# Unused expert slots between used ones instead of at the end

## The diff under test

The slots that may be unused are now 17, 19, 21, 23 and then 16, 18, 20. With n unused slots the first n of that list are taken. `spares_to` holds, for each slot, how many of the listed spares stand at or before it, and the tile number of a slot is its own number less the spares in use up to it. A spare slot has the same tile number as the slot before it, and by that it gets the row `DUMP`. The table has seven more VectorE instructions, and TensorE's branches stand at the seven listed slots.

```diff
--- before.py
+++ after.py
@@ -535,6 +535,8 @@
 ROW = D + 4
 COL_TOKEN, COL_FACTOR = D, D + 1
 SLOTS = TILES + E - 1
+SPARE_FIRST, SPARE_LAST = (17, 19, 21, 23), (16, 18, 20)
+SPARES = SPARE_FIRST + SPARE_LAST
 DUMP = E * REGION
 
 
@@ -601,7 +603,10 @@
         tile_mark = sb("tile_mark", [1, E, TILES - 1], F32)
         over = sb("over", [1, E, TILES - 1], F32)
         upto = sb("upto", [1, E, E], F32)
-        slot_no = sb("slot_no", [1, SLOTS, E], F32)
+        slot_no = sb("slot_no", [1, SLOTS], F32)
+        spares_to = sb("spares_to", [1, 2, SLOTS], F32)
+        tile_at = sb("tile_at", [1, SLOTS + 1], F32)
+        unused = sb("unused", [1, 2], F32)
         passed = sb("passed", [1, SLOTS, E], F32)
         weighed = sb("weighed", [1, SLOTS, E], F32)
         alternate = sb("alternate", [1, E], F32)
@@ -678,12 +683,13 @@
             g.iota(dump_u[:, :], [[1, 1]], base=DUMP, channel_multiplier=1).then_inc(consts, 1)
             g.iota(tile_mark[:, :, :], [[0, E], [P, TILES - 1]], base=P, channel_multiplier=0,
                    allow_small_or_imprecise_dtypes=True).then_inc(consts, 1)
-            g.iota(slot_no[:, :, :], [[1, SLOTS], [0, E]], base=0, channel_multiplier=0,
+            g.iota(slot_no[:, :], [[1, SLOTS]], base=0, channel_multiplier=0,
                    allow_small_or_imprecise_dtypes=True).then_inc(consts, 1)
+            g.memset(spares_to[:, :, :], 0.0).then_inc(consts, 1)
 
             g.memset(alternate[:, :], 1.0).then_inc(consts, 1)
             g.memset(upto[:, :, :], 1.0).then_inc(consts, 1)
-            pool.wait_ge(consts, 14)
+            pool.wait_ge(consts, 15)
             g.affine_select(out=before_b[:, :], in_=before_b[:, :], compare_op=ALU.is_gt, fill=0.0, base=0,
                             pattern=[[1, P]], channel_multiplier=-1).then_inc(consts, 1)
 
@@ -693,7 +699,11 @@
 
             g.iota(padding[:, COL_TOKEN:COL_TOKEN + 1].bitcast(U32), [[1, 1]], base=TOKENS,
                    channel_multiplier=1).then_inc(consts, 1)
-            pool.wait_ge(consts, 18)
+            for a, spares in enumerate((SPARE_FIRST, SPARE_LAST)):
+                for n, at in enumerate(spares):
+                    end = spares[n + 1] if n + 1 < len(spares) else SLOTS
+                    g.memset(spares_to[:, a, at:end], n + 1.0).then_inc(consts, 1)
+            pool.wait_ge(consts, 19)
             g.indirect_dma_start(routed, bass.IndirectOffsetOnAxis(ap=dump_u[:, 0:1], axis=0), padding[:, :],
                                  None).then_inc(padded, 16)
 
@@ -759,7 +769,7 @@
 
             exponential(0, 0)
             exponential(1, 1)
-            act.wait_ge(consts, 18)
+            act.wait_ge(consts, 19)
             highs(0, 0)
             exponential(2, 0)
             highs(1, 1)
@@ -873,7 +883,7 @@
             centre(0, 0)
             high_x(2, 0)
             maximum(1, 1)
-            dve.wait_ge(consts, 18)
+            dve.wait_ge(consts, 19 + len(SPARES))
             lows(0, 0)
             centre(1, 1)
             high_x(3, 1)
@@ -923,7 +933,15 @@
             done(v.tensor_tensor(upto[:, :, :], upto[:, :, :], tiles[:, :].unsqueeze(1).broadcast_to([1, E, E]), ALU.mult))
             done(v.tensor_reduce(ends[:, :], upto[:, :, :], AX_X, ALU.add))
 
-            done(v.tensor_tensor(passed[:, :, :], slot_no[:, :, :],
+            done(v.tensor_scalar(unused[:, 0:1], ends[:, E - 1:E], -1.0, float(SLOTS), ALU.mult, ALU.add))
+            done(v.tensor_scalar(unused[:, 1:2], unused[:, 0:1], -float(len(SPARE_FIRST)), 0.0, ALU.add, ALU.max))
+            done(v.tensor_scalar(small[:, 0, :], spares_to[:, 0, :], unused[:, 0:1], None, ALU.min))
+            done(v.scalar_tensor_tensor(out=small[:, 0, :], in0=spares_to[:, 1, :], scalar=unused[:, 1:2],
+                                        in1=small[:, 0, :], op0=ALU.min, op1=ALU.add))
+            done(v.memset(tile_at[:, :], -1.0))
+            done(v.tensor_tensor(tile_at[:, 1:SLOTS + 1], slot_no[:, :], small[:, 0, :], ALU.subtract))
+            tile = tile_at[:, 1:SLOTS + 1]
+            done(v.tensor_tensor(passed[:, :, :], tile.unsqueeze(2).broadcast_to([1, SLOTS, E]),
                                  ends[:, :].unsqueeze(1).broadcast_to([1, SLOTS, E]), ALU.is_ge))
             done(v.memset(expert[:, :], -1.0))
             done(v.tensor_reduce(expert[:, 1:SLOTS + 1], passed[:, :, 0:E - 1], AX_X, ALU.add))
@@ -938,12 +956,13 @@
                                  tiles[:, :].unsqueeze(1).broadcast_to([1, SLOTS, E]), ALU.mult))
             done(v.tensor_reduce(small[:, 1, :], weighed[:, :, 0:E - 1], AX_X, ALU.add))
 
-            done(v.tensor_tensor(small[:, 2, :], slot_no[:, :, 0], small[:, 1, :], ALU.subtract))
+            done(v.tensor_tensor(small[:, 2, :], tile, small[:, 1, :], ALU.subtract))
             done(v.tensor_scalar(small[:, 2, :], small[:, 2, :], float(P), None, ALU.mult))
             done(v.scalar_tensor_tensor(out=small[:, 3, :], in0=now, scalar=float(REGION), in1=small[:, 2, :],
                                         op0=ALU.mult, op1=ALU.add))
             done(v.tensor_scalar(small[:, 4, :], small[:, 3, :], -1.0, float(DUMP), ALU.mult, ALU.add))
-            done(v.tensor_tensor(small[:, 4, :], small[:, 4, :], passed[:, :, E - 1], ALU.mult))
+            done(v.tensor_tensor(small[:, 5, :], tile_at[:, 0:SLOTS], tile, ALU.is_equal))
+            done(v.tensor_tensor(small[:, 4, :], small[:, 4, :], small[:, 5, :], ALU.mult))
             done(v.tensor_tensor(small[:, 3, :], small[:, 3, :], small[:, 4, :], ALU.add))
             done(v.tensor_copy(table[:, 2, :], small[:, 3, :]))
 
@@ -1015,7 +1034,7 @@
 
             up(0, 0)
             up(1, 1)
-            pe.wait_ge(consts, 18)
+            pe.wait_ge(consts, 19)
             pe.wait_ge(loads, 16)
             turn(0, 0, first=True)
             up(2, 0)
@@ -1306,7 +1325,7 @@
 
             def row_of(s):
 
-                return read(pe, 2, s, DUMP) if type(s) is int and s >= TILES else None
+                return read(pe, 2, s, DUMP) if type(s) is int and s in SPARES else None
 
             def if_used(row, work, done):
```

## The computation

```python
N, D = x.shape                        # 2304, 512
logits = x @ w_gate
e_idx = np.argmax(logits, axis=1)
...
for e in range(E):                    # 8 experts
    mask = e_idx == e
    if not mask.any():
        continue
    h = np.maximum(x[mask] @ w1[e], 0.0)      # w1[e]: 512 x 1024
    ye = h @ w2[e]                            # w2[e]: 1024 x 512
    out[mask] = gate_w[mask, None] * eom[mask, e, None] * ye
```

## The kernel as it stood

| what | value |
|---|---|
| time, median of 3 runs | 889.17 us (887.88 to 891.12) |
| span of the profiled execution | 887.4 us |
| TensorE busy | 781.6 us (88%) |
| VectorE busy | 545.5 us (61%) |
| ScalarE busy | 435.6 us (49%) |
| up products high by high (line 1330) | 176, 8 for each used slot |
| chain of waits, TensorE's share from 700 us on: down / up / hidden turn / x turn | 39.5% / 35.9% / 5.6% / 2.6% |

### Its profile

How to read it: one execution, slowest core, us unless ns; L and a number is a source line. 1 busy time by engine, 2 the same in 40 slices (tenths; PEclk the granted TensorE clock), 3 DMA queues, 4 the chain that set the end, 5 groups by cost and what they waited for, 6 DMA issues and landing times. The chain is left out here.

```text
span 887.4 us, 16042 instructions
## 1 busy us (share of the span) xinstructions
PE 781.6 (88%) x4289; PEld 619.3 (70%) x4290; DVE 545.5 (61%) x1302; ACT 435.6 (49%) x894; POOL 220.0 (25%) x173
## 2 busy tenths in 40 slices
PE   2699999999998889999999997369999999989981
PEld 1566666676666678888888875258788888878871
DVE  3889999999997267667667663755371431173112
ACT  1698888888887123323323321355462432273223
POOL 2354454454541321221221210000100100010001
PEclk9699999999999899999999998589999999999996
DMA  7334435334220500000000000776284151076000
GB/s 231 80 81 122 120 80 139 89 84 120 68 69 1 202 1 25 13 24 24 12 24 23 13 25 25 266 276 232 77 289 134 60 212 41 30 243 227 27 25 7
DMA packets 32306, 85.15 MB, mean 96 GB/s; under 512 B 4545, under 2 KB 4545, under 8 KB 32129
## 3 DMA queue, kind: packets, MB, share of 16 engines
q1 hardware_dynamic: 28160, 73.77, 27.3%
q0 software_dynamic: 3520, 9.74, 2.9%
q10 hardware_dynamic: 576, 1.06, 0.3%
HBM read 72.70 MB, written 13.69 MB: 97 GB/s over the span
## 5 line engine op out<-in xcount | busy, mean ns | idle before, releaser
L1169 POOL DMA_INDIRECT out<-moe_y,moe_token x25 | 28.1, 1125 | 300.1 <-ACT moe_y L1198 300.1
L1254 DVE TENSOR_TENSOR moe_ht_lo<-moe_ht_ps,moe_ht_hi 128x1024 fp32r<-128x1024 f32 x25 | 30.6, 1222 | 93.7 <-ACT moe_ht_hi L1192 93.7
L1330 PE MATMUL moe_h_ps<-moe_w_hi,moe_x_hi 128*128 x176 | 73.8, 419 | 13.9 <-DVE moe_w_lo L1264 11.0
L362 DVE TENSOR_TENSOR att_pt_lo<-att_t_ps,att_pt_hi 128x512 fp32r<-128x512 f32 (+2 forms) x128 | 73.7, 598 | 8.5 <-ACT att_pt_hi L258 8.2
L1264 DVE TENSOR_TENSOR moe_w_lo<-w_raw,moe_w_hi 128x1024 f32 x56 | 64.9, 1221 | 16.0 <-ACT moe_w_hi L1208 15.0
L1359 PE MATMUL moe_y_ps<-moe_w_hi,moe_ht_hi 128*128 x176 | 72.3, 411 | 2.4 <-DVE moe_ht_lo L1254 2.4
L258 ACT CAST att_pt_hi<-att_t_ps 128x512 fp32r<-128x512 f32 (+2 forms) x128 | 60.3, 522 | 23.3 <-PE att_t_ps L480 22.8
L1330 PE MATMUL moe_h_ps<-moe_w_lo,moe_x_hi 128*128 x176 | 71.5, 406 | 0.0
L1330 PE MATMUL moe_h_ps<-moe_w_hi,moe_x_lo 128*128 x176 | 71.4, 406 | 0.0
L1359 PE MATMUL moe_y_ps<-moe_w_lo,moe_ht_hi 128*128 x176 | 70.1, 398 | 0.0
L1359 PE MATMUL moe_y_ps<-moe_w_hi,moe_ht_lo 128*128 x176 | 70.0, 397 | 0.0
(11 more groups left out here) (223 smaller groups left out, 2104.9 us busy)
## 6 DMA issues: line engine op xcount, KB each, us to landing
w_raw<-in_w SPq DMA_DIRECT2D x72, 512.0 KB, 5.6
att_q_raw<-in_qT SPq DMA_DIRECT2D x32, 288.0 KB, 4.0
att_k_raw<-in_kT SPq DMA_DIRECT2D x32, 288.0 KB, 5.4
moe_x_row<-routed SPq DMA_DIRECT2D x25, 258.0 KB, 3.0
att_v_raw<-in_v SPq DMA_DIRECT2D x16, 320.0 KB, 3.2
att_w_raw<-in_w_out SPq DMA_DIRECT2D x1, 2048.0 KB, 9.4
att_w_raw<-in_w_in SPq DMA_DIRECT2D x8, 256.0 KB, 3.1
routed<-ffn_padding ACTq DMA_DIRECT2D x4, 258.0 KB, 3.9
```

The costliest lines, as they stand in the source:

```text
L362: nc.vector.tensor_tensor(pt_cols(pt_lo, x), t_out(x), pt_cols(pt_hi, x).bitcast(F32), ALU.subtract).then_inc(pt_lo_ready[x], 1)
L1169: g.indirect_dma_start(out, bass.IndirectOffsetOnAxis(ap=token[:, k:k + 1], axis=0), y[:, k % 2], None, bounds_check=TOKENS - 1, oob_is_er ...
L1254: v.tensor_tensor(ht_lo[:, :], ht_ps[:, :], ht_hi[:, :].bitcast(F32), ALU.subtract).then_inc(ht_lo_ready, 1)
L1330: done = t.matmul(h_ps[:, n * 512:(n + 1) * 512], xs[:, b, k * P:(k + 1) * P], ws[:, bass.ds(par, 1), k, n * 512:(n + 1) * 512], start=(k ...
```

## On the chip

New time over old: 1.0089, so slower.

The kernel with the change takes 897.18 us (median of 4 runs, 896.1 to 898.85), beside 889.46 us for the kernel before; the ratio is 1.0089 with a 95% interval of 1.007 to 1.0108. It is 7.7 us slower, where I had forecast 2.3 us and given 886 to 897.

A forecast was written before the change was run, and what follows sets the result against it. The prediction took TensorE to set the end where the change acts, each used slot costing about 12.5 us. Terms: -11.8 + 9.4 + 1.5 + 1 + 2.2 = +2.3 us, so 891.5 us; range 886 to 897.

The forecast's parts named there:

- What is saved behind the last products: After the last down products the span ran on 18.5 us; with no spare there 6.2 us, so 11.8 us saved.
- a spare breaks the overlap at two places: Per middle spare: 2.35 us before down products, split of hidden tile uncovered; 0.8 us at the next relu, uncovered.
- The sum of these gaps: Both broken overlaps around each spare in the middle, for three spares: 9.4 us added.
- The queue term: TensorE's queue branches and loads three values per slot, about 0.6 us each, partly hidden by queued products: 1.5 us added.
- The clock: Products behind three interior gaps run slower, at 0.3 to 1.8 us each: 2.2 us added; called the doubtful term.
- The table: Seven more chained VectorE steps cost 1.4 us if nothing hides them; taken as 1 us added.

## Looking back

### Why the prediction was wrong

The main cause of the loss: between used slots a spare takes away the work that hides TensorE's waits. From slot 16 on TensorE needed 104.5 us to the end of the last products instead of 85.5, 19.0 us more, and the shorter end gave back only 11.9. With the same table and branches but the spares put back at the end, the kernel took 890.11 us (ratio 1.0014, interval 0.9999 to 1.003), with them in the middle 897.18.

Point by point:

- What is saved behind the last products, forecast at 11.8 us: right, 18.5 us became 6.6.
- That a spare breaks the overlap at two places, once before the down products (no up products to cover the split of the hidden tile) and once before the next hidden turn (no down products to cover relu): right in kind.
- The sum of these gaps, forecast at 9.4 us plus 1.5 for queues, was 14.0 us. This is one of the two steps that failed. The 4.6 us above 9.4 are four things. The x turn of 0.44 us was subtracted from both waits of slots 18 and 20, though a used slot without gaps holds only one x turn: 0.9 us. The split of the next expert's weights on VectorE made the gap before slot 16's down products 3.68 us instead of 2.79: 0.9. In the gaps of slots 18 and 20 the hidden turn stood open with 1.09 us instead of 0.87, and ScalarE copied x, loaded registers and scaled the spare before the high half: 0.75 us each. Slot 23's up products started 1.24 us behind the hidden turn, since TensorE's own register loads and the x split came late: 1.3.
- The queue term was mis-sized and had the wrong shape: loads behind the down products cost nothing (the next up products followed without a gap), loads behind the hidden turn stood on the path. A new order on ScalarE and of the x turn alone brought nothing (898.72 us), since TensorE's three register loads, 1.99 us, stood beside ScalarE's walk, the x turn stood open 0.44 us at three places, and the clock cost more; moving the loads alone brought about 3 us (894.23), of which the profiles put 0.7 on a gap and 2.4 on the clock.
- The clock, forecast at 2.2 us for the products behind the gaps, was 5.0 us in the same measure: the down products of three slots took 7.41, 6.76 and 7.40 us instead of 5.6, and one group of up products 5.86 (4.0 us of it the low clock, the rest 0.26 us for each group that starts behind a gap). This is the second step that failed, and it rested on a misreading. I took 774.26 to 783.35 in the kernel before for 9 us of idle TensorE that had cost 0.26 us. The windows of the kernel before say otherwise (stretch, length, busy us of PE, PEld, DVE, ACT and POOL, then the granted clock):

```profile
774.30:783.30 9.00, 6.79 (x35) 5.42 (x33) 5.54 (x8) 7.02 (x9) 1.12 (x1) 1.00 0.24 73
...
780.90:783.30 2.40, 0.18 (x2) 0.00 (x0) 2.40 (x4) 1.53 (x3) 1.12 (x1) 1.00 0.88 275
```

The chain of waits ran through ScalarE there, but TensorE was busy 6.79 of those 9 us with other slots' products; its real gap was 2.3 us. So of the two gaps that I compared one had cost 1.8 us and one next to nothing, and both were short. Eight useless products in each of the three gaps brought the down products back to 5.85 to 5.86 us and the kernel to 892.59 us.
- The table, forecast at 1 us, costs about 0.2 us by ten traces against four, behind padding stores that take as long. This error went the other way.

2.3 us forecast, plus 3.1 for the gaps beyond what was allowed, plus 2.8 for the clock, less 0.8 for the table: 7.4, beside 7.7 measured. The range reached to 897 and missed by 0.2 us; the likeliest value was wrong by more than that says, since two errors of nearly 3 us had the same sign and neither had a wide enough place in the range.

What stays open: why the clock fell behind one gap of some 2.5 to 3.9 us and not behind another. In one run a gap with 1.52 us of work in it was followed by the low clock and one without any was not, and the gap before the last down products, 2.6 to 2.8 us long and without added work in twelve profiles, was followed by the low clock in nine of them and not in three.

### What to carry to other kernels

In a pipeline where slot s+1's work hides slot s's waits, an empty slot costs least behind the last used one, where nothing is left to cover: three spares took 12 us there and 19 us between used slots, and a row of three in the middle was the worst (900.82 us). Look at what an empty slot waits for before moving it: with the spares left at the end, skips that wait only for the order of signals took the kernel from 888.14 to 885.44 us, and with early register loads and a few useless products in the last gap as well it took 883.5. Of the three the times resolve only the first. And ask the windows of an engine, not the chain of waits, whether it is idle: a chain that runs through another engine says nothing about it.

### What the runs showed of the hardware

- Reading one value from a table into a register of an engine's queue took 0.64 us on TensorE's queue (a load of 0.30 us, an operation of 0.15, a bounds check of 0.02 and the issue around them) and about 0.53 on ScalarE's. The compare-and-branch instructions around them took from 0.07 to 0.35 us on TensorE's queue in the kernel before (21 at each of two lines, medians 0.08 and 0.21), so with a value read for it a branch is mostly the read. The Trainium skill (Advanced Engine Details and Errata, "Control Flow Timing") gives about 108 ns for a compare-and-branch; that lies within this trace's spread, and the trace's median at one of the two lines is twice as long.
- Work without use can shorten a kernel: 8 products, 2.1 us in all, in each of three gaps took it from 897.18 to 892.59 us. The products behind the first of these gaps took 7.40 or 7.41 us in all six profiles without the work and 5.86 in both with it.
- Such a saving moves: with the clock held in three gaps, a fourth group that had run in 5.86 us took 7.40, and the last group, 7.41 before, took 5.88 with nothing added ahead of it.
